# The first layer's input of twenty of 24 chunks turned through memory and VectorE's block transposes, and the attention beside the blocks begun four positions sooner

### What does this kernel compute?

```python
# r, k, v: (4, 8, 768, 48) fp32; w, u: (8, 48)
for t in range(S):
    cur = einsum('bhd,bhe->bhde', u * kt, vt)
    y[:, :, t] = einsum('bhd,bhde->bhe', rt, state + cur)
    state = w * state + einsum('bhd,bhe->bhde', kt, vt)
x = y as (3072 tokens, 384)
xn = x / sqrt(mean(x * x) + 1e-6) * rms_g          # layer 1, d_ff 1536
g = xn @ w_gate; x = (g * sigmoid(g) * (xn @ w_val)) @ w_out
out = (sigmoid(x @ w2_gate) * (x @ w2_val)) @ w2_out   # layer 2, d_ff 1536
```

### What was edited?

With the last unit of chunk c out at position E, the scaled rows of chunks 4 to 23 are written to a tensor in memory and loaded back in four transfers whose elements lie so that a transpose of 32x32 blocks completes the transpose of the whole tile. VectorE does it from `y_blocks` into `ps_x` at position E + 4, and the split follows at E + 5 (E + 3 before). TensorE's three transposes for these chunks go. From chunk 8 on all units of the attention begin four positions sooner; the high halves of the second layer's weight parts (`part_hi` on ScalarE) stay at the positions they had. The GpSimd order around them changes in one place, and SyncE's issue order takes in the new transfers.

```diff
@@ constants and buffers
+TURNED_PE = CHUNKS_AHEAD - 1
...
+        y_rows = nc.dram_tensor("y_rows", (2, P, DM), f32, kind="Internal").ap()
...
+        y_blocks = sb("y_blocks", [P, DM])
...
@@ positions
-                begins[2 + n * 28 // (last - first) if j == 0 else 3 * NF * j + n * 32 // (last - first)] = a
+                begins[2 + n * 28 // (last - first) if j == 0 else 3 * NF * j - 4 + n * 32 // (last - first)] = a
...
+        def blocks_turned_at(at):
+            return ended_before(at, 4)
 
         def input_at(at):
-            return ended_before(at, 3)
+            return ended_before(at, 5)
...
@@ SyncE
+            def send_rows(c):
+                sp.wait_ge(xs_done, c + 1)
+                if c >= TURNED_PE + 2:
+                    sp.wait_ge(y_blocks_in, 64 * (c - TURNED_PE - 1))
+                sp.dma_start(y_rows[c % 2], y[:, :]).then_inc(y_sent, 16)
+
+            def load_blocks(c):
+                sp.wait_ge(y_sent, 16 * (c - TURNED_PE + 1))
+                if c > TURNED_PE:
+                    sp.wait_ge(xs_turned, c)
+                for a in range(4):
+                    src = y_rows[c % 2].rearrange("(q t) (m b i) -> b t m q i", q=4, m=KC, b=4)[a]
+                    sp.dma_start(y_blocks[32 * a:32 * (a + 1), :].rearrange("t (m q i) -> t m q i", m=KC, q=4),
+                                 src).then_inc(y_blocks_in, 16)
...
             load_weights(3)
             load_chunk(6)
             load_weights(4)
+            send_rows(4)
+            load_blocks(4)
             load_chunk(7)
-            for m in range(5, NF):
-                if m == 9:
-                    load_chunk(8)
-                load_weights(m)
+            load_weights(5)
+            load_weights(6)
+            load_weights(7)
+            send_rows(5)
+            load_blocks(5)
+            load_weights(8)
+            load_chunk(8)
+            load_weights(9)
+            load_weights(10)
+            send_rows(6)
+            load_blocks(6)
+            load_weights(11)
             load_chunk(9)
             load_part(0)
+            send_rows(7)
+            load_blocks(7)
...
-                for n in (i, i + 1):
-                    store_part(n)
+                store_part(i)
                 if c * P == FIRST[j + 1]:
                     store_y1(j - 1)
+                send_rows(c)
+                load_blocks(c)
+                store_part(i + 1)
...
@@ GpSimd
@@ -810,8 +848,8 @@
                 if i + 2 < NPREP:
                     part_sums(i + 2)
                 finish_bonus(c)
+                norm_factor(c)
                 part_lo(i + 1)
-                norm_factor(c)
                 if i + 3 < NPREP:
                     part_sums(i + 3)
...
@@ ScalarE
+                a = turns_at(at - 4)
                 if a is not None and a >= FIRST_PREP * PAIRS and a % 2:
                     part_hi(2 * (a // PAIRS - FIRST_PREP) + a % PAIRS // 2)
...
@@ VectorE
-                if c >= 1:
+                if c > TURNED_PE:
+                    dve.wait_ge(y_sent, 16 * (c - TURNED_PE))
+                elif c >= 1:
                     dve.wait_ge(xs_turned, c)
...
+            def turn_blocks(c):
+                dve.wait_ge(y_blocks_in, 64 * (c - TURNED_PE + 1))
+                dve.wait_ge(xlo_done, c)
+                dve.transpose(ps_x[:, 0:DM], y_blocks[:, :]).then_inc(xs_turned, 1)
...
+                if blocks_turned_at(at) is not None:
+                    turn_blocks(blocks_turned_at(at))
...
@@ TensorE, beside()
-                if input_at(at) is not None:
-                    turn_input(input_at(at))
```

More of the change, by code:

```diff
@@ L235, in fused_attention_ffn @@
         xs_turned = sem("xs_turned")
+        y_sent = sem("y_sent")
+        y_blocks_in = sem("y_blocks_in")
         stored = [sem(f"stored{c}") for c in range(CB2)]
```

### Where does the old version spend its time?

How to read it: one execution, slowest core, us unless ns; L and a number is a source line. 1 busy time by engine, 2 the same in 40 slices (tenths; PEclk the granted TensorE clock), 3 DMA queues, 4 the chain that set the end, 5 groups by cost and what they waited for, 6 DMA issues and landing times.

```text
span 1009.9 us, 16928 instructions
## 1 busy us (share of the span) xinstructions
PE 1001.9 (99%) x5628; PEld 914.4 (91%) x5628; DVE 602.0 (60%) x1161; ACT 486.7 (48%) x1188; POOL 482.4 (48%) x595
## 2 busy tenths in 40 slices
PE   9999999999999999999999999999999999999998
PEld 8888888888888888888888889999999999999998
DVE  7855644444454445545444547668666866686665
ACT  6644434334343433343433426557555755575552
POOL 6744455555555557535615712626442635262222
PEclk9999999999999999999999999999999999999999
DMA  8523304231424043212125468755755575556531
GB/s 196 129 74 103 86 21 121 78 96 37 136 66 105 33 130 85 85 72 86 43 66 183 159 240 249 276 163 157 251 157 157 157 249 159 159 155 205 159 107 50
DMA packets 129484, 132.23 MB, mean 131 GB/s; under 512 B 80113, under 2 KB 98930, under 8 KB 128882
## 3 DMA queue, kind: packets, MB, share of 16 engines
q1 hardware_dynamic: 128146, 130.90, 43.2%
q10 hardware_dynamic: 1248, 0.20, 0.1%
HBM read 101.19 MB, written 29.88 MB: 130 GB/s over the span
## 4 chain that ended last, share of the span: by engine, by line
PE 96%; issue 2%; POOL 1%; DVE 1%; ACT 0%; DVEq 0%; POOLq 0%
PE acc L1583 14%; PE ps_g L1547 14%; PE ps_v L1547 14%; PE acc L1655 5%; PE acc L1653 5%; PE acc L1654 5%; PE ps_t L1503 3%; PE ps_y L1525 3%; PE ps_x L1631 2%; PE ps_x L1633 2%; PE ps_x L1632 2%; PE ps_y L1633 2%; PE ps_y L1631 2%; PE ps_y L1632 2%; PE ps_y L1521 1%
## 5 line engine op out<-in xcount | busy, mean ns | idle before, releaser
L742 POOL TENSOR_TENSOR xh<-stage,xh 128x384 fp32r<-128x384 f32 x96 | 98.5, 1045 | 192.9 <-ACT xh L997 191.6
L1583 PE MATMUL acc<-xh,arena 128*128 128x512 f32 x648 | 165.8, 399 | 0.5 <-DVE xh L1241 0.5
L1547 PE MATMUL ps_g<-xh,arena 128*128 128x512 f32 x648 | 164.6, 398 | 0.0
L1547 PE MATMUL ps_v<-xh,arena 128*128 128x512 f32 x648 | 164.4, 398 | 0.0
L1547 PEld LDWEIGHTS ps_v<-xh,arena 128*128 128x128 f32 x648 | 117.8, 188 | 22.3
L1547 PEld LDWEIGHTS ps_g<-xh,arena 128*128 128x128 f32 x648 | 117.7, 188 | 22.4
L1583 PEld LDWEIGHTS acc<-xh,arena 128*128 128x128 f32 x648 | 117.4, 188 | 22.7 <-DVE xh L1241 0.9
L891 ACT COPY dec<-ps_t 48x128 f32<-48x128 f32 x166 | 43.0, 259 | 166.4 <-PE ps_t L1498 165.4
L933 ACT CAST xh<-hid 128x512 fp32r<-128x512 f32 x72 | 44.7, 620 | 103.1 <-DVE hid L1236 103.1
L1654 PE MATMUL acc<-arena,xh 128*128 128x384 f32 x276 | 92.2, 334 | 0.0
L1653 PE MATMUL acc<-arena,xh 128*128 128x384 f32 x276 | 92.2, 334 | 0.0
(11 more groups left out here) (256 smaller groups left out, 2419.9 us busy)
## 6 DMA issues: line engine op xcount, KB each, us to landing
arena<-w_parts SPq DMA_DIRECT2D x160, 384.0 KB, 3.5
w_parts<-xh SPq DMA_DIRECT2D x24, 512.0 KB, 2.6
raw<-in_r SPq DMA_DIRECT2D x24, 192.0 KB, 2.9
raw<-in_v SPq DMA_DIRECT2D x24, 192.0 KB, 3.9
y<-y_stage SPq DMA_DIRECT2D x6, 768.0 KB, 4.5
dec<-y SPq DMA_DIRECT2D x4, 1152.0 KB, 6.7
w_down<-xh SPq DMA_DIRECT2D x12, 384.0 KB, 2.6
arena<-w_down SPq DMA_DIRECT2D x4, 1152.0 KB, 6.5
```

The source lines that it names most:

```text
L742: pool.tensor_tensor(h_part(p, u, 1), sig[:, u, :], h_part(p, u, 0).bitcast(f32), ALU.subtract).then_inc(hlo2_done, 1)
L1547: last = pe.matmul(out_ap, lhs, rhs, start=(done == 0), stop=(done == total - 1))
L1583: last = pe.matmul(acc[m][:, 0:tokens(n)], x, z, start=(f == 0 and e == 0), stop=(f == NF - 1 and e == 2), skip_group_check=True)
```

### How long did it take before?

| what | value |
|---|---|
| time, median of 3 runs (lowest to highest) | 1013.29 us (1011.82 to 1013.67) |
| the profiled execution's own time | 1011.75 us |
| its span in the profile | 1009.9 us |
| TensorE busy, share of the span | 1001.9 us, 99% |
| VectorE, ScalarE, GpSimd busy | 602.0, 486.7, 482.4 us |
| share of TensorE in the chain that ended last | 96% |
| granted clock of TensorE | 1.00 |
| span from 60 to 560 us: TensorE busy | 499.49 us of 500 |
| idle time of TensorE there, as the waits list it | 0.5 us, one wait |
| one mask of the scores on VectorE (L1176) | 424 ns |
| one add of the bonus on VectorE (L1207) | 558 ns |
| one product of gate or value on VectorE (L1230, L1236) | 687 and 685 ns |
| a chunk's load of one of r, k, v: 192 KB, issue to landing | 2.7 to 3.7 us |

### What did the forecast say?

TensorE, busy 499.49 of 500 us, was taken to bound the stretch where the change acts. 1013.3 - 6.6 for removed transposes + 10.4 for waits on the late bonus = 1017.1 us; predicted 1017 us, range 1006 to 1024 us.

### Faster or slower?

The kernel now needs 1.2% more time.

The changed kernel takes 1025.72 us (median of 4 runs, 1025.10 to 1026.05) against 1013.48 us for the kernel before beside it. The ratio is 1.0123, with a 95% interval from 1.0105 to 1.0140: slower by 1.2%. The profiled execution has a span of 1023.8 us against 1009.9 us.

What follows compares the result with a forecast made beforehand.

Steps and rivals of the forecast that it cites:

- The removed transposes: Three TensorE transposes for each of chunks 4 to 23 go; each chunk gives back 0.33 us, 20 chunks 6.6 us.
- The late bonus: GpSimd's bonus behind the weight part makes TensorE wait 1.3 us in each even chunk 8 to 22, 10.4 us.
- should just escape: Odd chunks, with shorter sums on GpSimd ahead of the bonus, were expected to cause no wait.
- just fit: A store and four loads fit the some 7 us between scaled rows and E + 4; loads land in 2.7 to 3.7.
- the slow-side risk: A late block load that holds VectorE in each chunk; no size of its own given.
- the usual half microsecond: Time VectorE, about half idle there, was expected to need for a transpose taken over from TensorE.
- The other side: Bonus early enough or VectorE's slack takes the delay: only removed transposes count, 1006.7 us; faster by over 0.2%: chance 0.27.

### Why was the prediction right in direction and wrong in size?

**Main cause.** The slowdown comes from GpSimd's instruction order under the new timing: the attention was moved four positions ahead and the second layer's weight parts beside it were not. From chunk 8 on GpSimd finishes a chunk's bonus (the term that VectorE adds to the outputs) only after a weight part. That part had started six positions ahead of the chunk's last outputs; now it started two ahead, and the bonus queued behind it, behind the next chunk's scaling and the sums of a later part, which are longest at the even chunks. With the whole change kept and only the parts moved along with the attention, the kernel took 1006.63 us, where the changed one took 1025.72 and the kernel before 1011.81 and 1013.48 in its two sets of runs. With the move alone, and no transfer or transpose changed, it took 1025.85 us. With the parts moved along, GpSimd's bonus at the same chunk 8 ended at 141.74 us, well before TensorE's last outputs at 147.16 us; in the changed kernel it ended at 152.71 us, with the last outputs at 147.08 us:

```profile
140.91 0.83 POOL L681 TENSOR_TENSOR bonus<-raw,dots 128x384 f32<-128x384 f32 x1
```

**The removed transposes, 20 times 0.33 us, 6.6 us: right in the sum, partly by luck.** With the parts moved along the kernel ran 6.4 us ahead at the end of the first layer's positions. Set beside the kernel with the move alone, the transposes of chunks 8 to 23 gave back 0.34 to 0.53 us each, 6.2 us together, more than 0.33. Those of chunk 5 gave 0.33 us, and those of chunks 4, 6 and 7 0.05 us or less. At chunks 4 and 6 the time went into waits that TensorE had anyway: they grew from 0.23 to 0.90 us and from 0.51 to 0.84 us. The two deviations cancel. In time the kernel gained 5.2 us: from the last add on the vector engine to the end of the span it took 4.9 us instead of 3.0 us. The last transfer of the output landed 3.2 us after that add instead of 2.2 us, which is about half of it; why is not shown.

**The late bonus, eight waits of 1.3 us, 10.4 us: right in place and nearly in size.** The bonus ended 8.3 us after the part began, as forecast. TensorE stood idle for 1.20 us at the first of them. Between the trace of the kernel with the parts moved along and that of the changed one, the distance grows by 1.24 to 1.58 us at exactly two positions after the last outputs of chunks 8, 10, ..., 22: 11.3 us in all. Moving the one instruction that finishes the bonus ahead of the part took all eight away and brought 14.7 us (1025.72 to 1011.06).

**The step that failed: the eight waits were taken for the whole price, the odd chunks "should just escape", and nothing else was in the sum.** The whole distance between those two traces is 19.1 us, so 7.8 us were put at nothing, most of the way from 1017 to 1025.7 us and enough to pass the upper end of the range at 1024. They are:

- 3.7 us in four delays six positions after the last outputs of the first chunk in each block, 0.9 us each. GpSimd has the chunk's second weight part ahead of the start of the next chunk's bonus in both kernels, but that part now comes two positions after the last outputs, where it had come two ahead. So VectorE gets its sums over the heads late, and right behind them it has the new block transpose:

```profile
163.33 1.01 POOL L677 TENSOR_TENSOR bonus<-bonus,u_all 128x384 f32<-128x384 f32 x1
...
164.38 0.55 DVE L1239 TENSOR_REDUCE dots<-bonus 128x8 f32<-128x384 f32 x1 [2.72 <-POOL bonus L677]
...
164.85 0.58 DVE L1260 STREAM_TRANSPOSE ps_x<-y_blocks 128x384 f32<-128x384 f32 x1
...
165.47 0.69 DVE L1282 TENSOR_TENSOR hid<-ps_v,hid 128x512 f32<-128x512 f32 x1
...
166.07 0.41 DVE L1215 TENSOR_TENSOR scoreT<-ps_t,cst 128x256 f32<-128x256 f32 x1
...
166.54 0.46 PE L1569 MATMUL ps_y<-state,rT 128*128 128x96 f32 x2 [0.68 <-DVE scoreT L1215]
```

In the changed kernel this is the start of chunk 9: the sums over the heads (L1239) wait 2.72 us for GpSimd, the block transpose, a product and the mask follow in VectorE's queue, and TensorE is idle 0.68 us for the mask. Without the block transpose on VectorE the same place costs 0.08 to 0.14 us; with the bonus finished ahead of the part it costs 0.2 us; with the next bonus started ahead as well, nothing. The full 0.9 us came only where both bonus steps were late and the block transpose stood behind them.

- 1.0 us in four delays of TensorE's own transposes of the keys, at the last outputs of the same chunks, 0.19 to 0.26 us each. At chunk 8 they start 0.05 us after GpSimd ends the scaling of the next chunk. They stay while the parts stay, in whatever order the bonus has.
- 2.2 us in the positions behind the last outputs of chunks 11, 15 and 19, the last of their blocks, two, three and six positions after. Here the odd chunks did not escape. With the bonus finished ahead of the part only 0.1 us of this is left; behind the other odd chunks nothing of size stands.
- 0.3 us six positions after the third chunk of a block, and 0.6 us in small pieces that were not taken apart.

**Transfers that "just fit" in some 7 us: nearly.** From the scaled rows to the last quarter of the blocks in place it took 6.2 to 7.5 us in the changed kernel. A quarter landed 2.4 us after its issue (2.1 to 3.5). VectorE waited for them 15.3 us in six waits in the changed kernel, and 13.2 us in nine in the one with the parts moved along, so for VectorE they were often late; but TensorE lost nothing by it, and the slow-side risk named in the prediction did not come about.

**A transpose of "the usual half microsecond" on VectorE: nearly right.** It takes 0.58 us. The Trainium skill, "VectorE: DVE Perf Modes", section "The three transpose paths", says that VectorE transposes in blocks of 32x32 only. The kernel is built for that: its transfers put the blocks in place first. No run here tries it otherwise.

**The other side, 1006.7 us if the bonus came early enough:** the kernel measured 1006.63 us with the parts moved along, and 1008.08 us with the parts left in place and both bonus steps put ahead of them on GpSimd. That the first comes so close is partly chance: the kernel before beside it took 1011.81 us, not the 1013.3 us of the sum, and the gain was 5.2 us and not 6.6. In the kernel as changed the condition did not hold.

### What carries over to other kernels?

Moving one stream of work ahead changes its place against every in-order queue that also serves a stream left behind. Walk each such queue once through a whole period after the move, for every result that it hands on, not only for the one that is late first: here the first collision was 11 us and the ones behind it 8 us. An engine that is half idle can still be late; what counts is what stands ahead of the awaited instruction, and a single move in that queue was worth about 15 us (1025.72 to 1011.06 us).

### What did the hardware show that was not expected?

A 128x384 fp32 transpose in 32x32 blocks from the on-chip buffer straight into the accumulation memory takes VectorE 0.58 us. Rearranging the tile through memory in pieces of 128 bytes took 2.4 us for a quarter in the median (2.1 to 3.5 us in the changed kernel), in transfers whose issue takes 0.62 us each in the median on SyncE's queue, and 6.2 to 7.5 us from the scaled rows to the last quarter. The transfers added about 35,000 packets to the 129,484 of before (164,366 on the page after), and with the parts moved along TensorE waited for none of them. On TensorE three transposes whose records are 0.27 us long held up the next work by only 0.33 us together at chunk 8, and taking them away from chunks 8 to 23 gave back 0.34 to 0.53 us each.
